# Earlier pads, gates and ranks, a last item in halves, and store waits on SP in an attention + MoE + MLP kernel

## Chip, cores and metric

The kernel runs on one core of a Trainium2 chip. The metric is the device time of one execution in microseconds (us); lower is better.

## What is computed

The reference has three stages on 3072 tokens of width 512, all in fp32.

```python
# 1: chunked attention, 4 batches x 8 heads x 768 tokens x 64: chunks of 32 queries see
#    8 memory keys, 16 tokens to the left, the chunk, 8 tokens to the right
a = softmax(q_c @ k_full.T / 8);  x[chunk] = a @ v_full
# 2: mixture of 8 experts, one expert per token
logits = x @ w_gate + modality_bias[modality_id]
e_idx = argmax(logits);  gate_w = softmax(logits)[e_idx]
out[mask] = gate_w * (relu(x[mask] @ w1[e]) @ w2[e])       # 512 -> 1024 -> 512
# 3: dense layer 512 -> 2048 -> 512
h = x @ w_in;  g = where(h > 0, h, exp(min(h, 0)) - 1);  result = g @ w_out
```

## The kernel before

One program drives five engines by semaphores: PE (matmuls), ACT (ScalarE), DVE (VectorE), POOL (GpSimd) and SP, which mostly issues DMAs. The order of each engine's work is written out by hand, and each engine runs it in that order; a wait holds up all that stands behind it on its engine.

**Attention and routing.** 24 tiles of 128 tokens. For each, PE does scores, turns the probabilities, multiplies with v, turns the normalised tile x (`turn_x`, L595) and multiplies it with w_gate (`gate`, L607). ACT copies the turned tile (`copy_xT`). Tiles are routed in four batches of 8, 4, 4 and 8 (`ROUTES`): DVE takes the logits, picks the expert, PE counts ranks inside each expert with matrices of ones (`ranks_in`, L628 to L631), DVE makes the slots, and POOL scatters each tile's rows to `xs` in HBM, one indirect DMA per tile (`scatter`, L457). `xs` has one region per expert.

**First items.** An item is 128 rows of one expert. After batch 2 (16 tiles) the expert with most tokens so far is picked (`pick_first`); its first two items are worked in plain fp32 (`layer1_plain` L674, `layer2_plain` L683) while batch 3 is routed. SP issues the expert's two w1 pieces (L370), waits for the scatters of the first 16 tiles, loads the rows of items 0 and 1 (L375), then issues the w2 pieces (L378).

**All items.** After batch 3, DVE works out tables of items: where each item's rows lie in `xs`, its expert's rank, and where its result goes in `ys`. Each expert's count need not be a multiple of 128, so a region's last item reads past its tokens. SP writes 128 rows of a real tile behind the end of each region (`pads`, L394, eight DMAs of 257 KB), waits for them, for all scatters and for the table, and loads item 2 (L384), then each next item. Items 2 on are worked in pairs of fp32r numbers, high and low: PE turns the rows (L660), ACT copies the high part (L906), DVE subtracts for the low part (L1183), `layer1` (L692 to L694) runs in two halves of 12 matmuls, `turn_h` (L701) turns h, `layer2` (L708 to L710) has 24. ACT stores y to `ys` in order. This execution has 26 items.

**Last item and the dense layer.** The last item's h is copied to a fixed place (ACT L993), turned whole (L798), its high part copied (L924) and low part subtracted (L1188) whole, then `layer2_part` runs; between stand turns of the dense layer's first tokens (`turn`, L792). The dense layer runs in 6 groups of 512 tokens, 16 steps each: `up` (L821 to L823) and `down` (L829 to L831). Results leave by indirect DMAs from POOL (`store`, L541), which then waits for each store to land and releases the buffer (`res_free`) for DVE's next copy (L1327). SP loads each group's tokens (L413), and DVE reads their ids at step 7 (L1306).

Of the kernel before, what the change touches and what calls it, by code (L numbers as in the profile page):

```python
# [14 lines left out]
P = 128  # L15
# [13 lines left out]
E = 8  # L29
# [39 lines left out]
PAD_SLOT = 5  # L69
# [74 lines left out]
def program(nc, args, out, dram, mem, mem_r, W_plain, W, staging):  # L144
# [8 lines left out]
    with ctx:  # L153
# [55 lines left out]
        pick_max, pick_vmax, tiles_first, pick_e, n_items = (consts.take(1)[0:1] for n in range(5))  # L209
        n_e, tiles_e, tiles_rest, end_rest, end_e, start_e, end_n, n_rest = (consts.take(E)[0:1] for n in range(8))  # L210
        row_off, dst_off, used, used_rest, rank_incl, rank_e, rk_e, first_part = (consts.take(E)[0:1] for n in range(8))
        rk_end = consts.take(E + 1)[0:1]
        multiples, more = (consts.take(E, N_TILES)[0:1] for n in range(2))
        item_at, at_live = (consts.take(TABLE)[0:1] for n in range(2))
# [74 lines left out]
        h_done, h_ready, h_turned, h_moved = sem("h_done"), sem("h_ready"), sem("h_turned"), sem("h_moved")  # L289
        hh_ready, hl_ready, layer2_done = sem("hh_ready"), sem("hl_ready"), sem("layer2_done")  # L290
# [55 lines left out]
        def _(sp):  # L346
# [22 lines left out]
            for n in range(PIECES):  # L369
                sp.dma_start(*w1_piece(w1, first_raw(n), e, n)).then_inc(first_staged[n], 16)  # L370
            for g in range(sum(ROUTES[FIRST_ROUTE])):
                sp.wait_ge(scattered[g % X_BUFS], 16 * (g // X_BUFS + 1))
            first = sp.value_load(first_row[0:1, 0:1], min_val=0, max_val=XS_ROWS - REGION)
            for i in range(FIRST_ITEMS):
                sp.dma_start(rows[i], xs[bass.ds(first + P * i, P), :]).then_inc(rows_loaded[i], 16)  # L375
            sp.wait_ge(summed, N_TILES - NBUF + 2)
# [14 lines left out]
            sp.wait_ge(pads_known, 1)  # L391
            for e in range(E):
                row = sp.value_load(pad_row[0:1, e:e + 1], min_val=0, max_val=XS_ROWS - P)
                sp.dma_start(xs[bass.ds(row, P), :], x[:, PAD_SLOT, :]).then_inc(pads_written, 16)  # L394
            sp.wait_ge(pads_written, 16 * E)
# [13 lines left out]
            wait_alone(sp, y_stored, items * 16 + 16, sp_seen)  # L409
            with sp.Fori(1, N_GROUPS) as n:  # L410
                wait_alone(sp, turned, GROUP * n, sp_seen)
                wait_alone(sp, ids_ready, n, sp_seen)
                sp.dma_start(gx, ys[bass.ds(n * T, T), :].rearrange("(t p) d -> p t d", p=P)).then_inc(gx_loaded, 16)  # L413
            for t in range(GROUP):
                sp.wait_ge(res_stored[t], 16 * N_GROUPS)

        @block.gpsimd
        def _(pool):
# [34 lines left out]
            def scatter(b):  # L453
                pool.wait_ge(slots_ready, b + 1)
                at, n = ROUTES[b]
                for g in range(at, at + n):
                    nc.gpsimd.indirect_dma_start(  # L457
                        out=xs[:, :], out_offset=bass.IndirectOffsetOnAxis(ap=slot_now[:, g:g + 1], axis=0),
                        in_=x[:, g % X_BUFS, :], in_offset=None).then_inc(scattered[g % X_BUFS], 16)
# [78 lines left out]
            def store(n, j, final=False):  # L538
# [9 lines left out]
            pool.sem_inc(res_free, GROUP)  # L548
            with pool.Fori(0, N_GROUPS // 2 - 1) as m:
                for u in range(2):  # L550
                    store(2 * m + u, u)
            store(N_GROUPS - 2, 0)
            store(N_GROUPS - 1, 1, final=True)

        @block.tensor
        def _(pe):
# [251 lines left out]
            turn(0, 3)  # L808
            layer2_part(0, offset_of(rank) + 2 * HALF, KF // 2, KF).then_inc(layer2_done, 1)
# [61 lines left out]
        def _(act):  # L871
# [105 lines left out]
            relu(2, 0, 0)  # L977
            relu(2, 0, 1)
            high_x(3, 1)
# [11 lines left out]
            last_h = mem[:, bass.ds(area_a[0] + F * ((items + 1) % 2), F)]  # L991
            act.wait_ge(h_ready, items * 2)
            nc.scalar.activation(h[0], last_h, ACT.Copy).then_inc(h_moved, 1)  # L993
            high_h(items - 1)
# [27 lines left out]
        def _(dve):  # L1022
# [115 lines left out]
            def pick_first():  # L1138
# [9 lines left out]
                nc.vector.tensor_scalar(first_row, pick_e, float(REGION), None, ALU.mult).then_inc(first_known, 1)  # L1148
                p.link(nc.vector.tensor_scalar(is_first, pick_vote, pick_vmax, None, ALU.is_equal))
# [60 lines left out]
            nc.vector.tensor_tensor(pad_row, n_e, region_row, ALU.add).then_inc(pads_known, 1)  # L1210
# [6 lines left out]
            c.link(nc.vector.tensor_scalar(n_items, end_rest[:, E - 1:E], tiles_first, None, ALU.add))  # L1217
# [4 lines left out]
            c.link(nc.vector.scalar_tensor_tensor(row_off, start_e, -float(P), region_row, ALU.mult, ALU.add))  # L1222

# [52 lines left out]
            c.link(nc.vector.scalar_tensor_tensor(dst_off, start_e, -float(P), end_n, ALU.mult, ALU.add))  # L1276
# [3 lines left out]
            nc.vector.tensor_tensor(item_dst, it_sum, item_at, ALU.add).then_inc(dst_known, 1)  # L1280
# [32 lines left out]
            low_h(items - 1)  # L1313
# [98 lines left out]
```

## Time and profile before

| | |
|---|---|
| median of 3 runs | 1017.7 us (1015.7 to 1018.5) |
| the profiled execution's own time | 1016.76 us |
| its span, first to last instruction | 1015.2 us |
| busy PE | 986.2 us, 97% of the span |
| busy DVE, ACT, POOL | 396.2, 325.8, 177.1 us |
| moved by DMA | 84.73 MB |
| granted PE clock, mean | 0.991 |

The profile page gives busy time by engine, the granted PE clock by stretch (1.00 is 2.4 GHz, 0.50 is 1.2 GHz), the chain of work that ended last, and the costliest groups of instructions. Times of single events are counted from the span's start.

### The profile page before, as it was taken

The page shows a single profiled execution, that of the slowest core. Times are in us where ns is not written, and L with a number is a line of the kernel's source. Part 1 is how long each engine was busy: PE and PEld are TensorE (multiplying, and loading weights), DVE is VectorE, ACT ScalarE, POOL GpSimd, SP SyncE. Part 2 cuts the span into 40 slices and gives each one's busy share as a digit, 9 for nine tenths or more (in the row PEclk, how much of TensorE's full clock was granted, in tenths as well). Part 3 has the DMA queues.
Part 4 walks back from the last instruction along what each step waited for, and adds up shares of the span by engine and source line. Part 5 has one row for each costly group of instructions (what it writes and reads, how often), then busy time and mean ns, then how long its engine had stood idle before and what let it go on. Part 6 is the DMA issues. An engine that isn't in the chain of part 4 may idle for free.

```text
span 1015.2 us, 16470 instructions
## 1 busy us (share of the span) xinstructions
PE 986.2 (97%) x5906; PEld 801.3 (79%) x5907; DVE 396.2 (39%) x692; ACT 325.8 (32%) x554; POOL 177.1 (17%) x125
## 2 busy tenths in 40 slices
PE   8999979999999999999999999999999999999996
PEld 7888637888888888877888888888888888888885
DVE  6587561222222222224443444434344443434332
ACT  3444421222222222223343333333333333333331
POOL 4032129200371900046000100100010000001001
PEclk9999989999999999999999999999999999999999
DMA  8899684311133521212010101100110100001001
GB/s 307 300 324 365 235 219 129 125 45 47 38 129 122 165 83 41 83 62 94 1 42 1 42 1 42 42 1 5 38 41 0 41 10 31 0 0 42 1 1 41
DMA packets 30286, 84.73 MB, mean 83 GB/s; under 512 B 4512, under 2 KB 4512, under 8 KB 30240
## 3 DMA queue, kind: packets, MB, share of 16 engines
q1 hardware_dynamic: 17488, 47.83, 14.0%
q0 software_dynamic: 8192, 29.39, 8.9%
q10 hardware_dynamic: 4560, 6.88, 1.8%
q8 instruction: 31, 0.51, 0.2%
q14 instruction: 15, 0.12, 0.0%
HBM read 62.54 MB, written 21.54 MB: 83 GB/s over the span
## 4 chain that ended last, share of the span: by engine, by line
PE 91%; DMA 3%; DVE 2%; issue 1%; POOL 1%; ACT 1%; SPq 0%; POOLq 0%; DVEq 0%; ACTq 0%
PE duo L822 9%; PE duo L821 9%; PE duo L823 9%; PE solo L708 4%; PE duo L692 4%; PE duo L693 4%; PE solo L710 4%; PE duo L694 4%; PE solo L709 4%; PE solo L829 4%; PE solo L831 4%; PE solo L830 4%; PE duo L829 4%; PE duo L831 4%; PE duo L830 4%; PE duo L701 2%
## 5 line engine op out<-in xcount | busy, mean ns | idle before, releaser
L821 PE MATMUL duo<-mem_r,W 128*128 128x512 f32 x384 | 153.6, 400 | 0.1
L822 PE MATMUL duo<-mem_r,W 128*128 128x512 f32 x384 | 151.9, 396 | 0.0
L823 PE MATMUL duo<-mem_r,W 128*128 128x512 f32 x384 | 151.2, 394 | 0.0
L1007 ACT ACTIVATE mem<-mem 128x512 f32<-128x512 f32 x96 | 60.7, 632 | 268.1 <-DVE mem L1336 268.1
L1339 DVE SCALAR_TENSOR_TENSOR mem<-duo,mem 128x512 f32<-128x512 f32 x96 | 66.3, 691 | 130.7 <-ACT mem L1009 130.7
L541 POOL DMA_INDIRECT out<-staging,mem x24 | 23.2, 966 | 510.6 <-DVE staging L1327 507.3
L1336 DVE TENSOR_SCALAR mem<-duo 128x512 f32<-128x512 f32 x96 | 66.3, 691 | 112.8 <-PE duo L823 112.1
L1341 DVE TENSOR_TENSOR mem_r<-mem,mem_r 128x512 fp32r<-128x512 f32 x96 | 69.6, 725 | 66.9 <-ACT mem_r L1011 66.9
L821 PEld LDWEIGHTS duo<-mem_r,W 128*128 128x128 f32 x384 | 72.5, 189 | 16.9 <-issue 0.7
L823 PEld LDWEIGHTS duo<-mem_r,W 128*128 128x128 f32 x384 | 72.1, 188 | 17.2
L822 PEld LDWEIGHTS duo<-mem_r,W 128*128 128x128 f32 x384 | 72.6, 189 | 15.4
L1011 ACT ACTIVATE mem_r<-mem 128x512 fp32r<-128x512 f32 x96 | 60.6, 632 | 72.6 <-DVE mem L1339 72.6
L708 PE MATMUL solo<-W,mem_r 128*128 x192 | 78.6, 409 | 2.3 <-issue 2.3
L692 PE MATMUL duo<-W,mem_r 128*128 x192 | 78.9, 411 | 1.9 <-DVE mem_r L1183 1.9
L829 PE MATMUL solo<-W,mem_r 128*128 128x512 f32 x192 | 76.5, 398 | 0.0
L693 PE MATMUL duo<-W,mem_r 128*128 x192 | 76.4, 398 | 0.0
L709 PE MATMUL solo<-W,mem_r 128*128 x192 | 76.4, 398 | 0.0
L694 PE MATMUL duo<-W,mem_r 128*128 x192 | 76.4, 398 | 0.0
L710 PE MATMUL solo<-W,mem_r 128*128 x192 | 76.4, 398 | 0.0
L829 PE MATMUL duo<-W,mem_r 128*128 128x512 f32 x192 | 75.6, 394 | 0.2
L831 PE MATMUL duo<-W,mem_r 128*128 128x512 f32 x192 | 75.8, 395 | 0.0
L831 PE MATMUL solo<-W,mem_r 128*128 128x512 f32 x192 | 75.5, 393 | 0.0
(201 smaller groups left out, 1523.5 us busy)
## 6 DMA issues: line engine op xcount, KB each, us to landing
W_plain<-in_qk SPq DMA_DIRECT2D x48, 312.0 KB, 5.8
W_plain<-in_v SPq DMA_DIRECT2D x48, 260.0 KB, 5.3
staging<-in_moe_w POOLq DMA_DIRECT2D x8, 1024.0 KB, 6.8
mem<-xs SPq DMA_DIRECT2D x27, 257.0 KB, 2.7
ys<-mem ACTq DMA_DIRECT2D x26, 256.5 KB, 3.8
mem<-ys SPq DMA_DIRECT2D x6, 1026.0 KB, 5.3
staging<-in_moe_w_in POOLq DMA_DIRECT2D x4, 1024.0 KB, 6.9
staging<-in_moe_w_out POOLq DMA_DIRECT2D x4, 1024.0 KB, 5.7
```

Source lines behind the costliest of these rows:

```text
L692: nc.tensor.matmul(psH[:, n, :], xh[j][:, kk, :], w_high, start=(kk == 0), stop=False)
L693: nc.tensor.matmul(psH[:, n, :], xh[j][:, kk, :], w_low, start=False, stop=False)
L694: done = nc.tensor.matmul(psH[:, n, :], xl[j][:, kk, :], w_high, start=False, stop=(kk == KD - 1))
L708: nc.tensor.matmul(psY[j][:, :], hh[:, kk, :], w_high, start=(kk == 0), stop=False)
L709: nc.tensor.matmul(psY[j][:, :], hh[:, kk, :], w_low, start=False, stop=False)
L710: done = nc.tensor.matmul(psY[j][:, :], hl[:, kk, :], w_high, start=False, stop=(kk == KF - 1))
L821: nc.tensor.matmul(psA[f % 2], w_in_at(0, kk, f), gxh[j][:, kk, :], start=(kk == 0), stop=False)
L822: nc.tensor.matmul(psA[f % 2], w_in_at(0, kk, f), gxl[j][:, kk, :], start=False, stop=False)
L823: done = nc.tensor.matmul(psA[f % 2], w_in_at(1, kk, f), gxh[j][:, kk, :], start=False, stop=(kk == KD - 1))
L829: nc.tensor.matmul(psR[t], gh[f % 4][:, rows_t], w_out_at(0, f), start=(f == 0), stop=False)
L830: nc.tensor.matmul(psR[t], gh[f % 4][:, rows_t], w_out_at(1, f), start=False, stop=False)
L831: return nc.tensor.matmul(psR[t], gl[f % 4][:, rows_t], w_out_at(0, f), start=False, stop=(f == KF2 - 1))
```

## The change

- Pads are worked out from the counts of the first 16 tiles (`pad_row` in `pick_first`). SP writes four of them between the w1 pieces and the loads of items 0 and 1, the other four between these loads and the w2 pieces; their source is tile slot 3 instead of 5. POOL waits for all eight before it scatters batch 3. SP no longer waits for pads before item 2.
- An expert's last item starts 128 rows before the end of its tokens and so overlaps the item before it; the tables take a minimum for this. Pads then matter only for experts with fewer than 128 tokens.
- PE turns and gates tile 23 ahead of its first plain matmuls, and does the ranks of batch 3 after one quarter of item 0's first layer instead of after three. ACT's order follows.
- Item 3's rows are turned between the two halves of item 2's first layer, and ACT copies them before the second relu.
- The last item's h is copied, turned and split into high and low in two halves.
- The waits for stores and the releases of `res_free` move from POOL to SP, into the loop that loads each group. POOL's stores are one loop.

```diff
-PAD_SLOT = 5
+PAD_SLOT = 3
...
             for n in range(PIECES):
                 sp.dma_start(*w1_piece(w1, first_raw(n), e, n)).then_inc(first_staged[n], 16)
+
+            def pad(o):
+                row = sp.value_load(pad_row[0:1, o:o + 1], min_val=0, max_val=XS_ROWS - P)
+                sp.dma_start(xs[bass.ds(row, P), :], x[:, PAD_SLOT, :]).then_inc(pads_written, 16)
+
+            sp.wait_ge(pads_known, 1)
+            for o in range(E // 2):
+                pad(o)
             for g in range(sum(ROUTES[FIRST_ROUTE])):
                 sp.wait_ge(scattered[g % X_BUFS], 16 * (g // X_BUFS + 1))
...
                 sp.dma_start(rows[i], xs[bass.ds(first + P * i, P), :]).then_inc(rows_loaded[i], 16)
+            for o in range(E // 2, E):
+                pad(o)
             sp.wait_ge(summed, N_TILES - NBUF + 2)
...
-            sp.wait_ge(pads_known, 1)
-            for e in range(E):
-                row = sp.value_load(pad_row[0:1, e:e + 1], min_val=0, max_val=XS_ROWS - P)
-                sp.dma_start(xs[bass.ds(row, P), :], x[:, PAD_SLOT, :]).then_inc(pads_written, 16)
-            sp.wait_ge(pads_written, 16 * E)
             for n in range(X_BUFS):
                 sp.wait_ge(scattered[n], 32)
...
             wait_alone(sp, y_stored, items * 16 + 16, sp_seen)
+            sp.sem_inc(res_free, GROUP)
             with sp.Fori(1, N_GROUPS) as n:
...
                 sp.dma_start(gx, ys[bass.ds(n * T, T), :].rearrange("(t p) d -> p t d", p=P)).then_inc(gx_loaded, 16)
+                for t in range(GROUP):
+                    wait_alone(sp, res_stored[t], 16 * n, sp_seen)
+                    sp.sem_inc(res_free, 1)
...
             def scatter(b):
                 pool.wait_ge(slots_ready, b + 1)
+                if b == FIRST_ROUTE + 1:
+                    pool.wait_ge(pads_written, 16 * E)
...
-                for t in range(0 if final else GROUP):
-                    wait_alone(pool, res_stored[t], 16 * (n + 1), pool_seen)
-                    pool.sem_inc(res_free, 1)
...
+            turn_x(N_TILES - 1)
             turn_rows(0, 0, 0)
-            turn_x(N_TILES - 1)
+            gate(N_TILES - 1)
             pe.wait_ge(xh_ready, 1)
             layer1_plain(0, 0, 0)
-            gate(N_TILES - 1)
+            turn_rows(1, 1, 0)
+            ranks_in(N_ROUTES - 1)
             layer1_plain(0, 0, 1).then_inc(h_done, 1)
-            turn_rows(1, 1, 0)
             layer1_plain(0, 1, 0)
-            ranks_in(N_ROUTES - 1)
             layer1_plain(0, 1, 1).then_inc(h_done, 1)
...
             layer1(0, offset_of(rank), 0)
+            turn_rows(3, 1, 1)
             layer1(0, offset_of(rank), 1)
-            turn_rows(3, 1, 1)
...
-            pe.wait_ge(h_moved, 1)
-            for kk in range(KF):
-                done = nc.tensor.transpose(psHT[:, kk // 4, P * (kk % 4):P * (kk % 4) + P], h[0][:, P * kk:P * kk + P], ident)
-            done.then_inc(h_turned, 1)
+            for part in range(2):
+                pe.wait_ge(h_moved, part + 1)
+                for kk in range(KF // 2 * part, KF // 2 * (part + 1)):
+                    done = nc.tensor.transpose(psHT[:, kk // 4, P * (kk % 4):P * (kk % 4) + P], h[0][:, P * kk:P * kk + P], ident)
+                done.then_inc(last_turned, 1)
             turn(0, 0)
             turn(0, 1)
-            pe.wait_ge(hh_ready, items)
-            pe.wait_ge(hl_ready, items)
             pe.wait_ge(y_ready, items)
...
+            pe.wait_ge(last_high, 1)
+            pe.wait_ge(last_low, 1)
             layer2_part(0, offset_of(rank) + 2 * HALF, 0, KF // 2)
             turn(0, 2)
             turn(0, 3)
+            pe.wait_ge(last_high, 2)
+            pe.wait_ge(last_low, 2)
...
+            copy_xT(N_TILES - 1)
             plain_x(0)
-            copy_xT(N_TILES - 1)
+            weigh(N_ROUTES - 1)
             plain_x(1)
-            weigh(N_ROUTES - 1)
...
             relu(2, 0, 0)
+            high_x(3, 1)
             relu(2, 0, 1)
-            high_x(3, 1)
...
+                nc.vector.tensor_tensor(pad_row, n_row, region_row, ALU.add).then_inc(pads_known, 1)
...
+            c.link(nc.vector.tensor_scalar(row_last, n_e, -float(P), 0.0, ALU.add, ALU.max))
+            c.link(nc.vector.tensor_tensor(row_last, row_last, region_row, ALU.add))
...
-            c.link(nc.vector.tensor_scalar(at_live, item_id[:, :, 0], n_items, None, ALU.is_lt))
-            c.link(nc.vector.tensor_tensor(at_live, at_live, item_at, ALU.mult))
-            nc.vector.tensor_tensor(item_row, it_sum, at_live, ALU.add).then_inc(rows_known, 1)
+            c.link(nc.vector.tensor_tensor(passed, begun, over_items(row_last), ALU.mult))
+            c.link(nc.vector.tensor_reduce(it_last, passed, AX.X, ALU.add))
+            c.link(nc.vector.tensor_tensor(it_sum, it_sum, item_at, ALU.add))
+            nc.vector.tensor_tensor(item_row, it_sum, it_last, ALU.min).then_inc(rows_known, 1)
+            c.link(nc.vector.tensor_tensor(it_last, it_sum, it_last, ALU.min))
```

On ACT and DVE the last item's copies and subtraction (L991 to L994, L1313) become loops over two halves of 512 columns in the same way, with the semaphores `last_high` and `last_low`.

## Rows read from the trace of the kernel before

**Rows 1.** The page, busy time: us (share of the span), instructions.
```profile
PE 986.2 (97%) x5906; PEld 801.3 (79%) x5907; DVE 396.2 (39%) x692; ACT 325.8 (32%) x554; POOL 177.1 (17%) x125
```

**Rows 2.** Waits of PE, whole span: us in total, times, longest.
```profile
PE solo L660 <- DMA mem<-xs: 6.9, 1, 6.9
...
PE duo L692 <- DVE mem_r L1183: 1.9, 1, 1.9
```

**Rows 3.** The chain that ended last, in time order: start, us, what.
```profile
117.27 1.72 PE duo L674 x4
...
121.14 0.96 POOL xs L457
...
132.44 8.60 DMA xs<-mem
142.03 5.00 DMA mem<-xs
...
165.51 0.87 PE duo L701 x8
...
169.16 0.44 PE solo L660 x4
```

**Rows 4.** Issues of SP in order of time: start, us, instructions.
```profile
97.24 1.05 SPq L370 DMA_DIRECT2D staging<-in_moe_w  x2
104.51 0.89 SPq L375 DMA_DIRECT2D mem<-xs  x2
...
121.98 10.10 SPq L394 DMA_DIRECT2D xs<-mem  x8
```

**Rows 5.** DMA issues near 98, 104.5 and 121 us: KB, us to landing.
```profile
staging<-in_moe_w SPq DMA_DIRECT2D x2, 1024.0 KB, 9.3
...
mem<-xs SPq DMA_DIRECT2D x1, 257.0 KB, 4.3
...
xs<-mem POOLq DMA_INDIRECT x1, 3.4
```

**Rows 6.** Stretches: busy of PE, PEld, DVE, ACT, POOL; clock; DMA share; GB/s.
```profile
106.00:108.00 2.00, 1.34 (x23) 0.90 (x13) 1.06 (x3) 0.81 (x2) 0.00 (x0) 1.00 1.07 350
122.00:133.50 11.50, 11.50 (x40) 6.03 (x39) 10.69 (x30) 5.86 (x7) 9.37 (x8) 1.00 0.95 272
133.50:141.00 7.50, 6.79 (x16) 2.66 (x14) 6.04 (x21) 2.78 (x2) 1.54 (x3) 1.00 0.87 198
...
160.80:164.40 3.60, 3.51 (x8) 2.77 (x9) 0.25 (x1) 0.20 (x1) 3.50 (x3) 0.53 0.66 177
...
454.57:457.96 3.39, 3.39 (x9) 2.64 (x8) 0.00 (x1) 0.00 (x0) 3.39 (x1) 0.51 0.59 223
```

**Rows 7.** Timeline around the end of attention: start, us, engine, line.
```profile
111.39 0.60 PE L595 MATMUL solo<-mem 128*128 128x128 f32 x4
...
114.06 0.95 PE L607 MATMUL solo<-mem 128*128 128x8 f32 x8
...
116.64 0.31 DVE L1106 TENSOR_TENSOR_SCAN mem<-mem 128x72 f32<-128x72 f32 x1
```

**Rows 8.** Timeline around the last item's second layer.
```profile
450.66 1.02 ACT L924 ACTIVATE mem_r<-duo 128x1024 fp32r<-128x1024 f32 x1 [2.93 <-PE duo L798]
...
452.15 1.23 DVE L1188 TENSOR_TENSOR mem_r<-duo,mem_r 128x1024 fp32r<-128x1024 f32 x1 [1.33 <-ACT mem_r L924]
...
453.75 0.50 PE L708 MATMUL solo<-W,mem_r 128*128 x1 [2.25 <-issue]
```

**Rows 9.** POOL's timeline, the fourth store of group 3.
```profile
838.83 0.96 POOL L541 DMA_INDIRECT out<-staging,mem  x1 [0.30 <-issue]
```

**Rows 10.** DVE's timeline, the reading of group 5's ids.
```profile
867.26 0.16 DVE L1306 CAST mem<-mem 128x4 int32<-128x4 f32 x1
```

**Rows 11.** The page, DMA issues: count, KB each, median us to landing.
```profile
mem<-ys SPq DMA_DIRECT2D x6, 1026.0 KB, 5.3
...
out<-staging,mem POOLq DMA_INDIRECT x24, 2.7
```

More of the change, by code:

```diff
@@ L208, in program @@
         ones_row, region_row, n_row, pick_vote = (consts.take(E)[0:1] for n in range(4))
-        pick_max, pick_vmax, tiles_first, pick_e, n_items = (consts.take(1)[0:1] for n in range(5))
+        pick_max, pick_vmax, tiles_first, pick_e = (consts.take(1)[0:1] for n in range(4))
         n_e, tiles_e, tiles_rest, end_rest, end_e, start_e, end_n, n_rest = (consts.take(E)[0:1] for n in range(8))
-        row_off, dst_off, used, used_rest, rank_incl, rank_e, rk_e, first_part = (consts.take(E)[0:1] for n in range(8))
+        row_off, row_last, dst_off, used, used_rest, rank_incl, rank_e, rk_e, first_part = (consts.take(E)[0:1] for n in range(9))
         rk_end = consts.take(E + 1)[0:1]
         multiples, more = (consts.take(E, N_TILES)[0:1] for n in range(2))
-        item_at, at_live = (consts.take(TABLE)[0:1] for n in range(2))
+        item_at, it_last = (consts.take(TABLE)[0:1] for n in range(2))
         item_id, begun, passed = (consts.take(TABLE, E)[0:1] for n in range(3))
@@ L289, in program @@
         h_done, h_ready, h_turned, h_moved = sem("h_done"), sem("h_ready"), sem("h_turned"), sem("h_moved")
+        last_turned, last_high, last_low = sem("last_turned"), sem("last_high"), sem("last_low")
         hh_ready, hl_ready, layer2_done = sem("hh_ready"), sem("hl_ready"), sem("layer2_done")
@@ L536, in _, with store @@
                     pool.dma_start(*w_out_piece(w_out, staging, m + 2)).then_inc(out_staged[m % 2], 16)
-            def store(n, j, final=False):
+            def store(n, j):
                 for t in range(GROUP):
@@ L543, in store @@
                         in_=res[t], in_offset=None).then_inc(res_stored[t], 16)
-                for t in range(0 if final else GROUP):
-                    wait_alone(pool, res_stored[t], 16 * (n + 1), pool_seen)
-                    pool.sem_inc(res_free, 1)
-            pool.sem_inc(res_free, GROUP)
-            with pool.Fori(0, N_GROUPS // 2 - 1) as m:
+            with pool.Fori(0, N_GROUPS // 2) as m:
                 for u in range(2):
                     store(2 * m + u, u)
-            store(N_GROUPS - 2, 0)
-            store(N_GROUPS - 1, 1, final=True)
         @block.tensor
@@ L989, in high_gx @@
                 nc.scalar.activation(gxh[j][:, :, P * t:P * t + P], psGX[t % 2][:, :].rearrange("p (k s) -> p k s", k=KD), ACT.Copy).then_inc(gxh_ready, 1)
[L991 to L994, printed above, removed]
+            for part in range(2):
+                last_h = mem[:, bass.ds(area_a[0] + F * ((items + 1) % 2) + BANK * part, BANK)]
+                act.wait_ge(h_ready, items * 2)
+                nc.scalar.activation(h[0][:, BANK * part:BANK * part + BANK], last_h, ACT.Copy).then_inc(h_moved, 1)
+            for part in range(2):
+                act.wait_ge(last_turned, part + 1)
+                nc.scalar.activation(hh.rearrange("p k s -> p (k s)")[:, BANK * part:BANK * part + BANK], psHT[:, part, :], ACT.Copy).then_inc(last_high, 1)
             high_gx(0, 0, 0)
@@ L1209, in _ @@
             c.link(nc.vector.tensor_copy(n_e, n_ps[0:1, :]))
-            nc.vector.tensor_tensor(pad_row, n_e, region_row, ALU.add).then_inc(pads_known, 1)
             c.link(nc.vector.tensor_tensor(more, n_e.unsqueeze(2).to_broadcast([1, E, N_TILES]), multiples, ALU.is_gt))
@@ L1216, in _ @@
             c.link(nc.vector.tensor_tensor_scan(end_rest, ones_row, tiles_rest, 0.0, ALU.mult, ALU.add))
-            c.link(nc.vector.tensor_scalar(n_items, end_rest[:, E - 1:E], tiles_first, None, ALU.add))
             nc.vector.tensor_scalar(live[:, 0:1], end_rest[:, E - 1:E], tiles_first, None, ALU.add).then_inc(live_known, 1)
@@ L1275, in _ @@
             c.link(nc.vector.tensor_tensor(end_n, end_n, n_e, ALU.subtract))
-            c.link(nc.vector.scalar_tensor_tensor(dst_off, start_e, -float(P), end_n, ALU.mult, ALU.add))
+            c.link(nc.vector.tensor_tensor(dst_off, end_n, region_row, ALU.subtract))
             dve.wait_ge(item_ranks_known, 1)
@@ L1279, in _ @@
             c.link(nc.vector.tensor_reduce(it_sum, passed, AX.X, ALU.add))
-            nc.vector.tensor_tensor(item_dst, it_sum, item_at, ALU.add).then_inc(dst_known, 1)
+            nc.vector.tensor_tensor(item_dst, it_sum, it_last, ALU.add).then_inc(dst_known, 1)
             def item(i, j):
@@ L1311, in low_gx @@
                                         gxh[j][:, :, P * t:P * t + P].bitcast(F32), ALU.subtract).then_inc(gxl_ready, 1)
-            low_h(items - 1)
+            for part in range(2):
+                dve.wait_ge(last_high, part + 1)
+                nc.vector.tensor_tensor(hl.rearrange("p k s -> p (k s)")[:, BANK * part:BANK * part + BANK], psHT[:, part, :],
+                                        hh.rearrange("p k s -> p (k s)")[:, BANK * part:BANK * part + BANK].bitcast(F32), ALU.subtract).then_inc(last_low, 1)
             low_gx(0, 0, 0)
```

## The prediction

> **What bounds the kernel now.** I read first how busy each engine is: PE works 986.2 of 1015.2 us [rows 1], so nothing but PE's 29 us of idle time, and what a low clock costs behind it, can be won; where PE has no gap, no other engine's saving moves the end. The waits of PE then say which gaps are large: one of 6.9 us for the rows of item 2, one of 1.9 us for the low part of item 3's rows [rows 2], and one of 2.25 us ahead of the last item's second layer [rows 8]. The table of stretches shows what stands behind the short ones: after the second and the third gap the granted clock is 0.53 and 0.51 [rows 6], near its lower level of 1.2 GHz, and matmuls start 0.43 us apart where the full clock has them 0.23 us apart. The chain of work says how the long wait arises: POOL begins batch 3's scatters at 121.14, the last is issued at 132.44 and lands 8.60 later, at 141.04, SP issues item 2's rows at 142.03 and they land at 147.03 [rows 3]. SP's eight pads are issued at 121.98 to 132.08, beside these scatters [rows 4], in a stretch where the DMA engines are 95% busy with only 272 GB/s [rows 6]. The first scatter of the batch landed in 3.4 us [rows 5], the last in 8.60: the excess of 5.2 is backlog, and half of the bytes in it are pads.
>
> **First part: gate and ranks of tile 23.** PE turns tile 23 at 111.39 to 111.99 in both kernels, as soon as DVE has divided it. The gate is at 114.06 now, as item 0's first quarter stands ahead of it [rows 7]. After the change ACT copies the turned tile at 112.0 to 112.65 (0.6 us), PE turns item 0's rows meanwhile (0.44 us, as [rows 3] has it for such a turn), and the gate runs at 112.7 to 113.6. Before it PE idles about 0.7 us that it did not idle, so all later plain matmuls are 0.7 us late. DVE's chain from the gate's end to one-hot now runs from 115.01 to 116.95 [rows 7], 1.9 us, so it ends at 115.6. The ranks now start when item 0's third quarter ends, at 117.27 + 1.72 = 118.99 [rows 3]. After the change the first quarter ends at about 115.7, item 1's rows are turned to 116.2, and the ranks start: 2.8 us earlier. What follows up to the first scatter stays, so POOL starts at about 118.4, not 121.14; I count 2.7 us. The eight issues took 11.3 us [rows 3]; I leave that, so the last is issued at 129.7.
>
> **The pads.** They leave this stretch. The last scatter then lands 3.4 to 8.6 us after its issue; the nearest row for a queue with only scatters in it is the first one's 3.4 [rows 5], and I take 4. So 133.7, not 141.04. The table is not later than that: DVE's links for it grow by two on 8 elements, two on 272 and one on 34, less three small ones, +0.8 us against 2.7 won. SP needs 0.99 to issue and the load 3 to 5 us: 137.7 to 139.7. PE wants the rows at about 140.3 (they land at 147.03, it starts 0.1 later and has then waited 6.9 [rows 2, 3]) plus 0.7 = 141.0, so the wait is gone with 1.3 to 3.3 us to spare. Even a landing of 6 us hides.
>
> **What the pads cost where they go.** SP's w1 issues end at 98.29 [rows 4]. A pad needs 1.40 us of SP (ten us for eight), the first a little less, so the early four are issued by 103.8, and SP's wait for the first 16 tiles' scatters ends close to that now too (its next issue is at 104.51). SP thus loses 0 to 0.3 us. The DMA queue is another matter. The second w1 piece lands at about 108.1 (the two take 9.3 in the median, the first 8.4), item 0's rows at 104.51 + 4.3 = 108.8 [rows 4, 5]. Four pads of 257 KB, 1.05 MB, now lie between them. At 350 GB/s, the pace just there, they take 3.0 us, at 272 GB/s 3.9, and at 198 GB/s 5.3 [rows 6]. I take the first, as these are plain rows and no scatter runs beside them: rows of item 0 at 111.8 (to 114.1), wanted at 111.93. So it is free by a hair, in place of 2 us of cover now. The other four pads follow by 117 (by 120 at the worst pace), against scatters from 118.4; w2 follows by 121 to 124, wanted at 130.
>
> A page of the Trainium skill speaks against this step: DMA: Bandwidth & Descriptors, section Queues, rings and completion order, has SP's transfers share one queue row, whose descriptors each engine consumes in ring order. By that rule the pads stand ahead of item 0's rows in full, as in the sum above, and a slow pace delays turn, gate and ranks together (first rival); if instead they were spread fairly over later transfers, the sum would be the same with more cover. The trace agrees so far as item 0's rows land just behind w1.
>
> **What PE gains there.** From 141.0 at full pace: a turn 0.44, half of item 1's second layer 3.44 (two times 1.72), half of item 2's first layer 2.78 (169.16 less 165.51 less 0.87), the turn of item 3's rows 0.44, the other half 2.78, and half of item 3's first layer 2.78 [rows 3]. That ends at 153.7 and now ends at 165.51: **11.8 us**. In it are 6.9 for rows, 1.9 for item 3's low part, about 2 and 1.6 for the two low clocks, less 0.7. Item 3's low part needs ACT's and DVE's 0.6 and 0.7 us behind relu's 0.6, and has the second half's 2.78 as its cover; without it the 1.9 return. ACT's store of item 0, POOL's split (it starts when item 1 ends) and DVE's low weights all move ahead with it.
>
> **Last item.** Now ACT copies eight turned blocks at 450.66 to 451.68, DVE subtracts at 452.15 to 453.38, and PE starts 0.37 later [rows 8]. DVE was idle for 1.33 before, so free at 450.82. After: four blocks are ready 0.44 earlier, ACT copies half in 0.6 (a little over half of 1.02), to 450.82, DVE subtracts half in 0.7 to 451.6, PE starts at 451.97: **1.8 us**. PE's own work till then ends at 451.5, so a gap of 0.5 us is left. Does the clock still fall? A gap of 0.66 in 106 to 108 left it at 1.00, and one of 1.9 did not [rows 2, 6]. So I take no fall and win 9 starts in 3.39 us less 9 at 0.232, that is **1.3 to 1.5 us**; the low bound is 0. The other half is split while 12 matmuls (2.78 us) run.
>
> **Store waits on SP.** These gain nothing, as PE has no gap in the dense layer. SP now loads a group's tokens only after the previous stores landed. Group 3's last store is issued at 838.83, lands 2.7 after its issue at about 842.5 [rows 9, 11]; the load takes 5.3 to about 848.5 [rows 11]; DVE reads the ids at 867.26 [rows 10]. So 18 us of cover hide it. Behind SP's new wait only that load is queued. The final stores are waited for as before: 0.
>
> **Sum.** 11.8 + 1.8 + 1.4 = 15.0 us off the profiled execution's 1016.76: 1001.8. The median of the runs lies 0.9 above that execution, so I say 1002.6.
>
> **Rivals.** (a) *Early pads hold up item 0's rows.* At 198 GB/s they land at 114.1: a gap of 2.9 instead of 0.7 with the gate behind it, so +2.2, and a gap that long lowers the clock, +1.6. The gain is 11.2: 1006.4. For it: the saturated queue; against it: the faster pace just before, and that pads are plain rows. 20%. (b) *Item 2's rows stay late.* If scatters alone build the same 8.6 us backlog, they land at 138.3, the rows at 139.3 + 5 = 144.3, a gap of 3.3 and a low clock behind it, 2: 1007.9. For it: the POOL pace of 1.4 us for 263 KB is itself 188 GB/s; against it: 3.4 us for the first. 12%. (c) *The last item's clock falls anyway,* after 0.5 us or because the low half comes late: 1004 to 1005.5. 10%. (d) *Slower: SP's store waits starve the dense layer.* Every load from group 2 on moves behind the stores; four loads must each be more than 18 + 4.5 us later than worked out to eat 18 us in all, for a time above 1020.8. Nothing in the rows comes near: 3%, with anything else that hangs on SP. (e) *The pads do nothing for the end,* as POOL's new wait takes the place of SP's: it is free up to 3 us past 118.4, and must last till about 133 to eat the 11.8. Pads would need 2 us each for that: 3% within 0.3%.
>
> **Chances.** Forecast 52%, its own range 999.8 to 1004; (a) 20, (b) 12, (c) 10, (d) 3, (e) 3. Faster by over 0.3% (about 3 us, what a measurement of this kernel can tell from no change) 94%, within 3%, slower 3%. The range from 999.8 to 1007.5 takes in (a) and (c) and half of (b).
>
> **What the profile after would show.** PE's turn of item 2's rows without a wait, near 141; scatters from about 118.4, the last landing in under 6 us; item 0's rows turned at 112; `turn_h` of item 2 near 153.7 with the clock at 1.00 from 110 to 170; the last item's second layer 0.4 to 0.5 us behind the turns, at full clock; the dense layer as long as before. I am wrong if PE waits at 112 for rows, if POOL waits for pads beyond 118.4, or if a gap at 141 stays.

## The result

| | before | after |
|---|---|---|
| median of 8 runs | 1016.68 us (1014.13 to 1018.59) | 1007.45 us (1004.25 to 1011.71) |
| span of the profiled execution | 1015.2 | 1003.8 |
| its own time | 1016.76 | 1005.42 |
| mean granted clock | 0.991 | 0.994 |

The ratio is 0.9914, with a 95% interval of 0.9892 to 0.9935: 8.7 us faster, between 6.6 and 11.0 (9.2 by the medians). The forecast was 15.0 us. The profiled execution of after lies 2 us below its median, so its 11.4 us off the span flatter the change.

The page and the waits of PE in the changed kernel (us in total, times, longest); these answer to [rows 1, 2]:

```profile
PE 982.1 (98%) x5906; PEld 797.8 (79%) x5907; DVE 397.2 (40%) x696; ACT 326.0 (32%) x556; POOL 177.6 (18%) x125
```

```profile
PE solo L714 <- DVE mem_r L1330: 1.7, 1, 1.7
...
PE solo L666 <- DMA mem<-xs: 1.3, 1, 1.3
```

The 6.9 us for item 2's rows and the 1.9 us at item 3 are gone. A new wait for rows, 1.3 us, has come (L666 is `turn_rows`, L714 the first matmul of `layer2`). The timeline of the changed kernel says which rows these are; it answers to [rows 3, 4, 7]:

```profile
96.50 0.96 POOL L469 DMA_INDIRECT xs<-mem  x1 [0.30 <-issue]
98.84 3.70 SPq L375 DMA_DIRECT2D xs<-mem  x4
105.55 2.02 SPq L384 DMA_DIRECT2D mem<-xs  x2
108.70 3.65 SPq L375 DMA_DIRECT2D xs<-mem  x4
113.46 0.66 PE L666 MATMUL solo<-mem 128*128 128x128 f32 x4 [1.25 <-DMA mem<-xs]
113.96 0.96 PE L613 MATMUL solo<-mem 128*128 128x8 f32 x8
118.71 0.38 PE L634 MATMUL solo<-mem 128*128 128x64 f32 x2
121.50 0.96 POOL L469 DMA_INDIRECT xs<-mem  x1 [24.04 <-DVE mem L1146]
143.49 0.60 PE L666 MATMUL solo<-mem 128*128 128x128 f32 x4
156.17 1.03 PE L707 MATMUL duo<-mem 128*128 128x128 f32 x8
```

The rows of item 0 are turned at 113.46, after the four early pads (98.84). The gate (L613) stands right behind this turn and runs at 113.96, no earlier than the 114.06 of before; the ranks (L634) at 118.71 and the first scatter at 121.50 are as late as before. But item 2's rows, at 143.49, cost no wait, and item 2's h is turned (L707) at 156.17, where before it was 165.35: 9.2 us, of the 11.8 forecast. The issues of SP around the early pads, in order (KB, us to landing), against [rows 5]: the second w1 piece, the first early pad, item 0's rows.

```profile
staging<-in_moe_w SPq DMA_DIRECT2D x1, 1024.0 KB, 12.3
...
xs<-mem SPq DMA_DIRECT2D x1, 257.0 KB, 10.4
...
mem<-xs SPq DMA_DIRECT2D x1, 257.0 KB, 7.9
```

Item 0's rows take 7.9 us where they took 4.3. The stretches there, with the columns of [rows 6]:

```profile
108.00:110.00 2.00, 2.00 (x40) 1.98 (x43) 0.00 (x0) 0.60 (x1) 0.00 (x0) 1.00 1.09 210
110.00:112.00 2.00, 1.73 (x24) 1.42 (x16) 1.06 (x3) 0.00 (x0) 0.00 (x0) 1.00 1.04 228
...
114.00:116.00 2.00, 2.00 (x12) 1.40 (x11) 0.91 (x5) 0.95 (x3) 0.00 (x0) 0.84 1.10 127
116.00:118.00 2.00, 2.00 (x4) 0.71 (x3) 1.55 (x7) 0.00 (x0) 0.00 (x0) 0.50 1.02 264
118.00:120.00 2.00, 2.00 (x13) 1.76 (x12) 0.37 (x2) 0.69 (x2) 0.00 (x0) 0.80 0.97 239
```

The engines are full and move 210 to 228 GB/s while the pads are written. Behind the gap the granted clock falls to 0.50, from about 115.4 to 118.8: 3.4 us at half speed, so 1.7 us lost.

### The profile page after: what moved, and what is told of

The parts are those of the page before. It is cut to its first block, busy times and chain, and to the rows that moved or that the text cites. A ratio compares the mean times of both kernels' runs of the same rounds, so it can differ in the third digit from the quotient of the medians.

```text
span 1003.8 us, 16489 instructions
## 1 busy us (share of the span) xinstructions
PE 982.1 (98%) x5906; PEld 797.8 (79%) x5907; DVE 397.2 (40%) x696; ACT 326.0 (32%) x556; POOL 177.6 (18%) x125
## 4 chain that ended last, share of the span: by engine, by line
PE 92%; DMA 3%; DVE 2%; issue 1%; SPq 0%; POOL 0%; ACT 0%; POOLq 0%; DVEq 0%; ACTq 0%
PE duo L830 9%; PE duo L831 9%; PE duo L832 9%; PE solo L838 5%; PE solo L714 4%; PE duo L700 4%; PE duo L838 4%; PE duo L840 4%; PE solo L716 4%; PE solo L715 4%; PE duo L698 4%; PE duo L699 4%; PE solo L840 4%; PE duo L839 4%; PE solo L839 4%; PE duo L707 2%
## 5 line engine op out<-in xcount | busy, mean ns | idle before, releaser
L1354 DVE TENSOR_SCALAR mem<-duo 128x512 f32<-128x512 f32 x96 | 66.3, 691 | 112.6 <-PE duo L832 111.8
L714 PE MATMUL solo<-W,mem_r 128*128 x192 | 77.8, 405 | 1.7 <-DVE mem_r L1330 1.7
```

Source lines behind the costliest of these rows:

```text
L714: nc.tensor.matmul(psY[j][:, :], hh[:, kk, :], w_high, start=(kk == 0), stop=False)
```

## Experiments

A yardstick first. The attention phase ends at 102.6 to 110.1 us in the 18 profiles taken, whatever the kernel (104.8, 105.2 and 106.3 in three of the kernel before). So the total of one execution says little about a stage, and I count the stage from PE's turn of tile 23's probabilities to the turn of item 2's h: 59.1 us before (106.28 to 165.35), 49.7 after (106.51 to 156.17). The forecast had put its end at 153.7, 47.4 us behind the same start. Each table row below gives medians, ratio to the kernel before, and this stage. "Low clock" is whether the clock of the one profile was below 1.00 in the 110s or early 120s.

| kernel | median us | ratio (95%) | stage | low clock |
|---|---|---|---|---|
| after_again | 1005.77 | 0.9910 (0.9883 to 0.9937) | 51.1 | yes |
| pads_behind_rows | 1002.95 | 0.9876 (0.9847 to 0.9904) | 49.9 | yes |
| behind_rows_again | 1002.57 | 0.9886 (0.9861 to 0.9911) | 47.0 | no |
| wide_fill | 1002.04 | 0.9877 (0.9852 to 0.9902) | 47.5 | no |
| pads_as_before | 1006.10 | 0.9916 (0.9886 to 0.9946) | 53.4 | no |
| pads_all_early | 1009.61 | 0.9953 (0.9936 to 0.9970) | 57.5 | yes |
| pads_behind_w2 | 1011.25 | 0.9967 (0.9946 to 0.9988) | 56.2 | yes |
| rows_behind_gate | 1005.54 | 0.9909 (0.9880 to 0.9938) | 51.3 | yes |
| gate_as_before | 1009.64 | 0.9933 (0.9913 to 0.9953) | 53.9 | yes |
| item3_as_before | 1009.98 | 0.9938 (0.9918 to 0.9958) | 52.9 | yes |
| last_item_whole | 1006.24 | 0.9907 (0.9886 to 0.9927) | 49.9 | yes |
| stores_on_pool | 1006.03 | 0.9889 (0.9865 to 0.9913) | 51.5 | yes |
| dve_short_loop | 1003.76 | 0.9903 (0.9868 to 0.9938) | 48.7 | yes |

**after_again.** No edit. 

> The changed kernel once more, beside the others of this group on one chip. Its earlier runs lay in two clusters, 1004 to 1006 and 1009 to 1012 us. Theory (pads ahead of item 0's rows in SP's queue set a variable stall near 113 us): again a spread of 5 us or more, mean gain 9 us against the kernel before. Rival (the spread comes from the chip or from the dense layer): the spread shows in every variant of this group alike.

Its six runs lay within 1004.3 to 1006.9: no two clusters. The gain is 9.1 us by the ratio, 9.9 by the medians. The wait for item 0's rows was 1.1 us and the low clock came. In the five profiles of kernels that share this stage (after, after_again, stores_on_pool, last_item_whole, whole_again) it takes 49.7 to 51.5 us, 50.6 in the mean, and the wait for item 0's rows is 1.3, 1.1, 1.5, 0 and 0.7.

**pads_behind_rows, behind_rows_again.** All eight pads behind the loads of items 0 and 1.

```diff
             sp.wait_ge(pads_known, 1)
-            for o in range(E // 2):
-                pad(o)
...
-            for o in range(E // 2, E):
+            for o in range(E):
                 pad(o)
```

> All eight pads issued behind the loads of items 0 and 1, ahead of w2; nothing else changed. Theory: item 0's rows land at about 109, PE's wait of 1.3 us at 112 and the low clock behind it (about 1.7 us) go, so 999.5 to 1001.5 us and a spread of 2 us or less; the ranks come near 116.3 and POOL's scatters start at 118.5 to 120 unless the pads hold them. Rival (the gap is PE's new order, waiting for ACT's copy of tile 23): no change, 1004 to 1010 us with the same two clusters.

> The same kernel as with all pads behind the loads of items 0 and 1, as the yardstick of this group. The first time it was 3 us faster than the changed kernel, though its profile had the clock at 0.50 from 112 to 118. Theory (the clock's fall there comes in some executions and not in others): 999.5 to 1005 us, with mean clocks from 0.994 to 0.997 and the faster runs at the higher clock.

The wait for item 0's rows is gone in both, and the first is 2.8 us faster by the medians (3.4 by the ratios) than after_again, on the same chip in the same group. The spread did not shrink (999.5 to 1004.8 and 998.8 to 1003.5), so it isn't made by the pads; that part of the theory falls. The second profile kept its clock and has the stage at 47.0, as forecast for the change itself; the first lost it without any wait for DMA. Stretches of the two, first the one with the low clock:

```profile
110.00:112.00 2.00, 1.74 (x13) 1.62 (x12) 0.68 (x1) 0.44 (x1) 0.00 (x0) 0.78 0.73 262
112.00:114.00 2.00, 2.00 (x11) 1.79 (x9) 0.00 (x0) 0.85 (x3) 0.00 (x0) 0.50 0.74 219
```

```profile
108.00:112.00 4.00, 3.75 (x23) 2.51 (x22) 1.73 (x8) 1.44 (x4) 0.00 (x0) 1.00 1.00 184
112.00:116.00 4.00, 4.00 (x17) 2.29 (x16) 3.40 (x17) 2.01 (x4) 0.55 (x1) 1.00 0.98 300
```

So the low clock, worth 2.9 us between these two stages, comes in one execution and not in another of the same kernel even when item 0's rows are in time; why isn't shown. With pads ahead of the rows it came in all nine profiles (in last_item_whole without a wait for the rows); in the six others of the changed stage (behind_rows twice, wide_fill, pads_as_before, pads_behind_w2, dve_short_loop) in three; in the kernel before in none of three.

**pads_all_early.** All eight pads ahead of the loads.

> All eight pads ahead of the loads of items 0 and 1, twice as many as in the changed kernel. Theory (the loads queue behind them): item 0's rows are turned 3.5 to 4.5 us later than with four, PE's gap there grows to about 5 us, and the kernel is 3 to 5 us slower than the changed one: 1009 to 1011 us. Rival (the queue doesn't matter, only PE's order): as the changed kernel, 1006 us.

The wait, from the waits of PE in this kernel and in its timeline:

```profile
PE solo L664 <- DMA mem<-xs: 7.0, 1, 7.0
```

```profile
118.44 1.11 PE L664 MATMUL solo<-mem 128*128 128x128 f32 x4 [6.95 <-DMA mem<-xs]
```

Four more pads add 5.7 us to the wait, 1.4 us each; 0.7 of it is that PE came 0.7 us earlier here, and the rows landed 5.0 us later (118.4 against 113.4), 1.25 us for each pad. To the median they add 3.8 us. This is the forecast's rival (a) at double dose. SP's issues show that the pads delay the loads in two ways:

```profile
99.22 9.61 SPq L375 DMA_DIRECT2D xs<-mem  x8
110.38 0.91 SPq L384 DMA_DIRECT2D mem<-xs  x2
```

The load of item 0's rows is issued 4.8 us later than with four pads (110.38 against 105.55), as SP has eight pads to issue first, and then lands in 8.0 us where it took 7.9 behind four pads and 5.3 and 5.2 with none ahead (pads_behind_rows, behind_rows_again). The engines stayed full, so what this run measures is the two together, not the engines' share alone.

**pads_behind_w2.** All eight pads behind w2.

> All eight pads behind w2 as well, so that w1, rows and w2 travel as in the kernel before and the pads fall in the empty stretch behind them. Theory: nothing is late ahead of the scatters; the pads land about 121 to 123 and hold batch 3's scatters by 1 to 3 us, which the slack ahead of item 2 takes: as the yardstick within 1 us. Rival (POOL's wait for the pads reaches the end): 2 us or more slower than the yardstick, with PE waiting for item 2's rows.

The rival came, and larger than its 2 us: by the medians 8.7 us slower than behind_rows_again. POOL waits for pads to 122.97, and SP's loads of item 2 come too late. POOL's and PE's timelines:

```profile
122.97 0.96 POOL L467 DMA_INDIRECT xs<-mem  x1 [26.99 <-DMA xs<-mem]
```

```profile
145.73 0.66 PE L664 MATMUL solo<-mem 128*128 128x128 f32 x2 [3.35 <-DMA mem<-xs]
```

Held by about 3 us, the scatters bring back a gap of 3.35 us: the slack ahead of item 2 is small, as the forecast's sum had it. The stage is 9.2 us longer than that of behind_rows_again: besides the gap the clock was low from 110 to 117 and again behind the gap (0.72 in 140 to 150). Of the places tried, the best for the pads is between the rows and w2.

**pads_as_before.** Pads from the final counts beside batch 3's scatters; SP waits for them and POOL no longer does. The lines of SP:

```diff
-            for o in range(E // 2):
-                pad(o)
-            for o in range(E // 2, E):
-                pad(o)
...
+            sp.wait_ge(pads_known, 1)
+            for o in range(E):
+                pad(o)
+            sp.wait_ge(pads_written, 16 * E)
             for n in range(X_BUFS):
                 sp.wait_ge(scattered[n], 32)
```

> The eight pads back beside batch 3's scatters, from the final counts, with SP waiting for them before item 2; all else as in the changed kernel. Theory: the 6.9 us wait for item 2's rows comes back, shortened by about 2.5 us because the gate and the ranks are earlier, with the low clock behind it: 1006 to 1010 us, spread 2 us or less. Rival (the pads' place is worth nothing, only their queue moved): 1001 us.

The last scatter landed in 8.1 us and PE waited 3.5 us for item 2's rows; expected was 6.9 less 2.5. The scatter here, then the same one in the changed kernel, then PE's wait here:

```profile
xs<-mem POOLq DMA_INDIRECT x1, 8.1
```

```profile
xs<-mem POOLq DMA_INDIRECT x1, 3.6
```

```profile
PE solo L663 <- DMA mem<-xs: 3.5, 1, 3.5
```

So the backlog was made by the pads. The time equals that of the changed kernel (1006.10 against 1005.77): where the change put the pads, they cost as much as they free.

**rows_behind_gate, gate_as_before, item3_as_before.** PE turns item 0's rows behind the gate; gate and ranks at their old places; item 3's rows behind both halves.

```diff
             turn_x(N_TILES - 1)
-            turn_rows(0, 0, 0)
             gate(N_TILES - 1)
+            turn_rows(0, 0, 0)
```

> PE turns item 0's rows behind the gate of tile 23 instead of ahead of it; pads as in the changed kernel. Theory: the late rows still stall PE, but no longer the gate; the ranks stand behind the first plain quarter either way, so scatters start at most 1 us earlier and the time stays within 1 us of the changed kernel, with the same two clusters. Rival (the loss is that the gate is held): 2 us or more faster.

> Tile 23's gate behind item 0's first plain quarter and the ranks behind three quarters, as in the kernel before, on PE and ACT; pads as in the changed kernel. Theory A (late rows of item 0 stall PE whatever the order): the wait for them stays near 1 us or grows, scatters start 2 to 3 us later than now, and item 2's rows still land ahead of PE's need or up to 1 us behind it: within 1 us of the changed kernel. Theory B (the thin work of turns and gate ahead of the first wide matmuls is what lets the clock fall at 112 to 118): the clock stays at 1.00 there and the kernel is 1 to 2.5 us faster.

> Item 3's rows are turned behind both halves of item 2's first layer again, and ACT copies them behind the second relu; all else as in the changed kernel. Theory (the early turn removes the 1.9 us gap and the 1.6 us of low clock behind it): 3 to 4 us slower than the changed kernel, a gap of about 1.9 us returning ahead of item 3. Rival (the clock falls there only because of the earlier, longer stall at item 2): 1.9 us slower, clock 1.00 behind the gap.

Behind the gate or ahead of it, the rows cost the same by the medians (1005.54 against 1005.77). The profile of rows_behind_gate can't say more: its clock had already fallen from 104 to 111, inside the attention phase, which ended late, and PE never waited for the rows. Gate and ranks at their old places are 2 us slower than the changed kernel by the ratios and 3.3 by the stage (3.4 to 3.6 against the medians of last_item_whole and stores_on_pool, in the same group), more than theory A allowed. Theory B's forecast failed too: the clock was at 0.50 from 112.0 to 118.8. But here it fell inside a wait of 2.2 us, so this is no clean test of B's cause. Half of the loss I had not listed: PE waits in front of item 2's first layer for DVE's low part.

```profile
PE solo L666 <- DMA mem<-xs: 2.4, 2, 2.2
PE duo L698 <- DVE mem_r L1196: 1.8, 1, 1.8
```

The ranks come at 123.33 instead of 118.71, and DVE's whole run of small table instructions with them, so item 2's low part (L1196) starts at 149.87 instead of 145.35. DVE's idle time ahead of `take_y`, which stands before it, is 1.42 us in both kernels, so nothing new held DVE there: it was late from the ranks on. Item 3's order is worth 2.3 us by the stage (52.9 against 50.6), 2.4 to 2.8 by the ratios, and 3.7 to 3.9 against the medians of last_item_whole and stores_on_pool; the gap of 1.8 returned, and the clock in 150 to 160 was 0.86. The 3 to 4 expected lie at the upper end of this.

**last_item_whole, whole_again, before_again, before_third.** The last item whole again, twice; the kernel before twice more. One execution each gave whole_again 1007.61 us (stage 50.7), before_again 1016.08 (59.9) and before_third 1013.13 (58.1).

> The last item's h copied, turned and split whole again; all else as in the changed kernel. Theory read from the changed trace (DVE starts its first half 1.33 us after its last use of y, as before, so the halves save only 0.6 us of DVE's work, and 1.5 us by the clock that no longer falls): 2.1 us slower than the changed kernel. The forecast had 3.2. Rival (the clock there falls or not by chance): 0.6 us slower with the clock at 1.00.

> The changed kernel with a whole last item once more. Theory (chance): the gap is 2.2 us, the clock either way, and the time from the turn of h to the dense layer is 10.6 us with the clock at 1.00 or 12.2 with the fall, against 10.1 in halves.

> The kernel before once more, for its profile. Theory (a low clock behind the 2.2 us gap at the last item comes by chance): the gap is 2.2 to 2.3 us, the clock behind it may be 0.5 or 1.00. Rival (this gap always lowers the clock): 0.5 for about 3.4 us behind it, as in the first profile. The attention phase ends 3 us or more apart between profiles of this kernel as well.

> The same kernel a third time, same expectations: if the clock behind the last item's gap is at 1.00 in one of three, the low clock there is chance; if it is low in all, the whole last item of the changed kernel was the odd one.

The stretches behind the gap, before_again and before_third:

```profile
452.00:456.00 4.00, 2.91 (x10) 2.34 (x11) 1.91 (x3) 0.09 (x2) 3.92 (x2) 0.80 0.83 311
456.00:460.00 4.00, 4.00 (x19) 3.33 (x18) 1.19 (x2) 1.09 (x2) 2.34 (x2) 0.77 0.23 33
```

```profile
452.00:456.00 4.00, 4.00 (x23) 3.37 (x23) 0.65 (x2) 0.79 (x2) 4.00 (x1) 1.00 0.58 219
```

The gap is 2.2 to 2.3 us in all five profiles of a whole last item. The clock fell behind it in two of three of the kernel before, and in none of two in the changed kernel. In last_item_whole, the gap, the turn of h and the start of the dense layer:

```profile
PE solo L714 <- DVE mem_r L1195: 2.2, 1, 2.2
```

```profile
438.48 1.03 PE L804 MATMUL duo<-mem 128*128 128x128 f32 x8
...
449.13 0.39 PE L827 MATMUL duo<-mem_r,W 128*128 128x512 f32 x1
```

From the turn of h to the dense layer it takes 10.65 us whole at full clock and 10.13 in halves (12.25 in the first profile of before, with the fall): the halves are worth 0.5 us for certain, and 1.6 more only where the clock would have fallen. By ratio, last_item_whole is not slower than the changed kernel.

In the kernel before, such falls are the usual case: of its 57 executions in the groups of runs 46 have a mean clock of 0.992 or less, as the two profiles with falls at item 3 and at the last item have, and 11 have 0.993 or 0.994, as before_third has. A mean doesn't say where the clock fell, and why the changed kernel kept it with a whole last item isn't shown.

**stores_on_pool.** Store waits and releases on POOL again.

> The waits for stores and the releases on POOL again, SP's loop without them; all else as in the changed kernel. Theory (SP's waits have 18 us of cover): no difference beyond 0.3 us in the dense layer's span. Rival (they cost or save something at every group): 0.5 us or more in each of five groups.

The dense layer of the two kernels, after and then stores_on_pool, to the end of the span: the same within 0.1 us. The move is worth nothing, as forecast.

```profile
450.54:1003.80 553.26, 544.99 (x2385) 440.99 (x2383) 229.86 (x338) 192.01 (x309) 36.53 (x28) 1.00 0.07 24
```

```profile
454.94:1008.30 553.36, 544.99 (x2385) 441.00 (x2383) 229.81 (x338) 192.00 (x309) 36.55 (x28) 1.00 0.07 24
```

**wide_fill.** pads_behind_rows plus two wide matmuls, whose result nobody reads: each multiplies the identity by 512 columns of a tile already done, into a free PSUM buffer.

```diff
                 turn_probs(s)
+                if s == N_TILES - 1:
+                    wide(s - 2)
...
             gate(N_TILES - 2)
+            wide(N_TILES - 3)
```

> The yardstick plus two wide matmuls (128x128 by 128x512, results unused) in PE's gaps of 0.7 and 0.3 us at the end of attention. Theory (the clock falls at 112 to 118 because PE's work there is thin): it stays at 1.00 in this stretch; the two cost 0.5 to 1.0 us beyond the gaps and give back up to 3: 0 to 2 us faster than the yardstick with mean clocks of 0.997 throughout. Rival (the fall has another cause): clocks as in the yardstick and 0.5 to 1 us slower.

Mean clocks of its six runs are 0.996 to 0.998, against 0.994 to 0.998 for the yardstick, and it is no slower: 0.5 us faster by the medians, which is within the noise. The clock stayed at 1.00 there in its one profile, which behind_rows_again did without the two matmuls too: it doesn't settle the cause of the falls. There is a hint for the theory: 8 of the 18 runs of pads_behind_rows, behind_rows_again and dve_short_loop have a mean clock of 0.995 or less, and none of these six.

**dve_short_loop.** The timeline and the chain of the changed kernel showed why the halves win little.

```profile
440.89 0.75 DVE L1212 TENSOR_SCALAR mem<-solo,mem 128x512 f32<-128x512 f32 x1 [4.51 <-PE solo L716]
441.05 1.09 ACT L1006 ACTIVATE mem_r<-duo 128x512 fp32r<-128x512 f32 x2 [2.41 <-PE duo L805]
...
442.98 1.29 DVE L1330 TENSOR_TENSOR mem_r<-duo,mem_r 128x512 fp32r<-128x512 f32 x2 [1.33 <-ACT mem_r L1006]
443.99 0.50 PE L714 MATMUL solo<-W,mem_r 128*128 x1 [1.67 <-DVE mem_r L1330]
```

```profile
441.40 0.06 DVEq L1309
...
441.50 0.06 DVEq L1310
...
441.96 0.06 DVEq L1309
...
442.06 0.06 DVEq L1310
...
442.93 0.05 issue
442.98 0.70 DVE mem_r L1330
```

ACT's first half is ready at about 441.6, DVE starts on it at 442.98. Between, DVE's sequencer (DVEq in the views) goes through lines 1309 and 1310, its loop over items and the test in it, 0.55 us a round: with 26 items the last three of 15 rounds are empty. The experiment ends this one loop at round 12, which leaves out what only inputs with more items need.

```diff
-            with dve.Fori(1, N_ITEMS // 2 + 1) as m:
+            with dve.Fori(1, 13) as m:
```

> The kernel with all pads behind the loads of items 0 and 1, and DVE's loop over items ended at the last iteration that does work here (12 of 15; this leaves out the iterations that only inputs with more items need). Theory (between its last use of y and the last item's low half DVE steps through three empty iterations, 1.3 us): DVE starts the first half right behind ACT's high half, 1.3 us earlier, and PE's gap ahead of the last second layer falls from 1.7 to about 0.4 us; 1.3 us faster than 1002.6, so 1001.3. Rival (DVE waits for something else there): the gap stays at 1.7.

PE's wait and DVE's start in this kernel:

```profile
PE solo L712 <- DVE mem_r L1328: 0.4, 1, 0.4
```

```profile
438.95 1.29 DVE L1328 TENSOR_TENSOR mem_r<-duo,mem_r 128x512 fp32r<-128x512 f32 x2
```

The gap fell from 1.7 to 0.4 us and the time from the turn of h to the dense layer from 10.13 to 8.83: 1.3 us, as expected. The total doesn't show it (the median of 1003.76 is above the yardstick's 1002.57, and two of six runs were at 1009.5 and 1011.8), so as a whole it is inconclusive; the stretch itself is not.

The fastest kernels are pads_behind_rows and wide_fill, some 12 us faster than before and 3 to 4 faster than the change as it stands.

## Why the prediction was wrong

- **Direction and the main mechanism: right.** The pads made the backlog (last scatter 8.60 and 8.1 us with them, 3.6 without), the wait for item 2's rows and the one at item 3 are gone, and the dense layer is unchanged. With the pads behind item 0's rows and the clock kept, the stage took 47.0 us where the sum had 47.4.
- **The step that failed: "What the pads cost where they go".** I took four pads at 350 GB/s, the pace of the loads just before, for 3.0 us, and a loss of 0 to 0.3 us at SP, so rows of item 0 at 111.8, "free by a hair". They landed at 105.55 + 7.87 = 113.42. Against the 108.8 of before that is 4.6 us: 1.0 because SP issued the load later (105.55, not 104.51) and 3.6 in the queue (7.9 us to landing, not 4.3). With the pads in them, stretches moved 210 to 228 GB/s. That pace stood in [rows 6], at 198 to 272 GB/s for a stretch of such writes, and I used it as the bad end only. PE waited 1.25 us (0 to 1.5 in the five profiles that share the stage), gate and ranks with it, and the scatters started at 121.5 instead of 118.4. By the medians early pads cost 2.8 us, by the ratios 3.4 (after_again against pads_behind_rows).
- **Rival (a), at 20%, is what came**, in kind: late rows with the gate behind them, and a low clock. Its price was 2.2 + 1.6 us, and the stage came out 2.3 us (3.2 in the mean of five profiles) longer than forecast. That its 1006.4 lies so near the 1007.45 is in part luck, as it still holds 3.2 us for the last item, most of which didn't come.
- **The clock ahead of the first items: missed.** Nothing in the sum had it fall there. It fell in all nine profiles with early pads, in three of the six without, and in none of the kernel before. Pads_behind_rows and behind_rows_again put a fall at 2.9 us of the stage. Part of it is inside what early pads cost by the medians; how much isn't settled, as only one execution of each of the two kernels compared there has a profile. In the profile of after the split is plain: up to the turn of item 2's rows it took 37.0 us (106.51 to 143.49) where the sum had 34.7, and the 2.3 are 1.25 of wait and 1.7 of low clock, less the 0.7 of idle time that the sum had put there. From that turn on it took 12.7 us, as forecast.
- **Last item: mis-sized.** Forecast 1.8 + 1.4, measured 0.5 plus a clock that falls or not. The 1.8 read DVE's idle 1.33 us as DVE being free; it was stepping through its loop. The 1.4 took one fall of the clock for a rule. The same goes for the 1.6 at item 3: before_third had 1.00 from 160 to 170, where the first profile had 0.83.
- **Sum.** The two profiles account for their own 11.4 us: 9.4 in the stage (59.1 less 49.7) and 2.1 at the last item (12.25 less 10.13), less 0.2 by which attention ended later; the rest is the same within 0.1. So of the 15.0, 2.3 went in the stage and 1.1 at the last item, where the fall of the clock in the kernel before helped. The measured 8.7 (9.2 by the medians) is less than 11.4 because the median of after lies 2.0 above its profile. How much of this is falls of the clock and how much the attention phase, in which the change moves nothing and which ended 7.5 us apart in the 18 profiles, isn't settled.
- **The range.** The forecast's own range, 999.8 to 1004, was missed; the wide one reached to 1007.5, with 1007.45 at its very edge, and the gain came out at 0.58 of the forecast. Two terms, the pads' pace and the clock at the last item, were best cases.

## What to carry to other kernels

A transfer put ahead of an urgent load on the same issuing engine can delay it twice, while it is issued and while it is moved. Take its pace from a stretch of such transfers, not from the loads beside it, and look at what the load's issue waits for. Idle time between two instructions of an engine may be its sequencer running out a loop: look at the chain or at register steps before counting the engine as free. A clock that fell behind a gap of 2 us in one profile need not fall in the next execution, nor in the changed kernel; look at several profiles before it goes into a sum, and give it a chance of its own.

## What the runs showed of the hardware

- The rule of the Trainium skill (DMA: Bandwidth & Descriptors, section Queues, rings and completion order) that an engine consumes the descriptors of one queue row in ring order agrees with the runs: item 0's rows landed 5.2 and 5.3 us after their issue with eight pads behind them, 7.9 with four ahead. PE waited 0 us for them with no pad ahead, 0 to 1.5 us with four (2.2 in gate_as_before, where it came earlier), 7.0 with eight.
- Four stores of 257 KB in 2 KB rows, ahead of a load, made it land 4.6 us later (after against before), four more 5.0: 1.15 to 1.25 us for each, 210 to 230 GB/s with the engines full, where loads beside them ran at 350 to 415 GB/s. SP's issues of such stores stand 0.9 to 1.3 us apart, so SP's share and the engines' aren't told apart here.
- The clock fell to 0.50 without a long gap in PE's work (pads_behind_rows, from about 111.1 to 118): since 106 PE's gaps were 0.67 and 0.26 us, and it went from short turns of 128 columns to the gate. It stayed at 1.00 through gaps of 2.2 us behind such turns in three of five profiles.
- An empty round of a loop with a test on a register takes 0.55 us on DVE.
